# Attention, then two layers of experts: VectorE's first quotient placed ahead of its first maximum, and one halving of the sums of squares moved from GpSimd to VectorE

### Which function is being tuned?

```python
q_s, k_s = q * scale, k * scale                 # scale = 64 ** -0.25
def phi(x):
    h = einsum('bhsd,md->bhsm', x, omega) - sum(x * x, axis=-1) / 2
    return exp(h - max(h, axis=-1)) / sqrt(128)
q_p, k_p = phi(q_s), phi(k_s)
kv  = einsum('bhsm,bhsd->bhmd', k_p, v)
z   = sum(k_p, axis=2)
out = einsum('bhsm,bhmd->bhsd', q_p, kv) / (einsum('bhsm,bhm->bhs', q_p, z) + 1e-6)
x   = out as [2304 tokens, 512]                 # goes to the dense layer and the experts
```

### What was edited?

VectorE's `front` did the first quotient of unit i-1 between the first and second maximum of unit i+1; now it does all of it (denominator, reciprocal, divide) ahead of the first maximum, and the second quotient's denominator and reciprocal take the places of the first's. GpSimd halves the squares of a token and head down to 16 partial sums where it went on to 8 (multiplication and two additions a unit where there were three), and VectorE's `norms` sums 16 values for each of the 18 columns. The tile of partial sums is twice as large and lies elsewhere; `ve` is packed closer for it. The counts on the semaphores follow.

```diff
--- before.py
+++ after.py
@@ -94,7 +94,7 @@
     qkT = [at(f"qkT{a}", [P, T2, P], 18432 + 4608 * a) for a in range(2)]
     qfT = at("qfT", [P, RJ, P], 27648)
     kvz = at("kvz", [P, VW], 32256)
-    sq8 = [at(f"sq8{a}", [P, 2 * RJ, 8], 32800 + 576 * a) for a in range(2)]
+    sq16 = [at(f"sq16{a}", [P, 2 * RJ, HD // 4], 59008 + 1152 * a) for a in range(2)]
     om_r = at("om_r", [P, FEAT], 33952)
     om2 = at("om2", [P, FEAT], 34464)
     ssq = [at(f"ssq{a}", [P, 2 * RJ], 34976 + 96 * a) for a in range(2)]
@@ -102,7 +102,7 @@
     rec = at("rec", [P, RJ, 1], 35232)
     qk = [at("qk0", [P, 2 * RJ, HD], 36352), at("qk1", [P, 2 * RJ, HD], 63168)]
     stage = [at(f"stage{a}", [P, WCH], 40960 + 4096 * a) for a in range(2)]
-    ve = [at(f"ve{a}", [P, VROW], 53760 + 4704 * a) for a in range(2)]
+    ve = [at(f"ve{a}", [P, VROW], 53760 + 2624 * a) for a in range(2)]
     sqt = at("sqt", [P, 2 * RJ, HD], 49152)
     xs = at("xs", [P, RJ, 2, HD], 67776)
 
@@ -169,7 +169,7 @@
             if isinstance(i, int) and i == 2:
                 eng.wait_ge(g_s0, PG)
             else:
-                eng.wait_ge(g_sq, 4 * i - 11)
+                eng.wait_ge(g_sq, 3 * i - 8)
             eng.dma_start(qk[a][:, :, :].rearrange("p j d -> p (j d)"),
                           qk_n[bass.ds(i, 1), :, :].rearrange("i p r -> (i p) r")).then_inc(ld_qk[a], 16)
 
@@ -247,16 +247,15 @@
         def squares(i, n, a):
 
             need(eng, ld_qk[a], 16 * (n + a))
-            need(eng, g_sq, 4 * i - 4)
+            need(eng, g_sq, 3 * i - 3)
             eng.tensor_tensor(sqt[:, :, :], qk[a][:, :, :], qk[a][:, :, :], ALU.mult).then_inc(g_sq, 1)
             w = HD // 2
-            for s in range(2):
-                eng.wait_ge(g_sq, 4 * i - 3 + s)
-                eng.tensor_tensor(sqt[:, :, 0:w], sqt[:, :, 0:w], sqt[:, :, w:2 * w], ALU.add).then_inc(g_sq, 1)
-                w //= 2
-            eng.wait_ge(g_sq, 4 * i - 1)
+            eng.wait_ge(g_sq, 3 * i - 2)
+            eng.tensor_tensor(sqt[:, :, 0:w], sqt[:, :, 0:w], sqt[:, :, w:2 * w], ALU.add).then_inc(g_sq, 1)
+            w //= 2
+            eng.wait_ge(g_sq, 3 * i - 1)
             need(eng, v_sq, i - 1)
-            eng.tensor_tensor(sq8[a][:, :, :], sqt[:, :, 0:w], sqt[:, :, w:2 * w], ALU.add).then_inc(g_sq, 1)
+            eng.tensor_tensor(sq16[a][:, :, :], sqt[:, :, 0:w], sqt[:, :, w:2 * w], ALU.add).then_inc(g_sq, 1)
 
         def squares_first(g):
 
@@ -265,12 +264,11 @@
             t = slice(2 * GT * g, 2 * GT * (g + 1))
             eng.tensor_tensor(sqt[:, t, :], qk[1][:, t, :], qk[1][:, t, :], ALU.mult).then_inc(g_s1, 1)
             w = HD // 2
-            for s in range(2):
-                eng.wait_ge(g_s1, 4 * g + 1 + s)
-                eng.tensor_tensor(sqt[:, t, 0:w], sqt[:, t, 0:w], sqt[:, t, w:2 * w], ALU.add).then_inc(g_s1, 1)
-                w //= 2
-            eng.wait_ge(g_s1, 4 * g + 3)
-            eng.tensor_tensor(sq8[1][:, t, :], sqt[:, t, 0:w], sqt[:, t, w:2 * w], ALU.add).then_inc(g_s1, 1)
+            eng.wait_ge(g_s1, 3 * g + 1)
+            eng.tensor_tensor(sqt[:, t, 0:w], sqt[:, t, 0:w], sqt[:, t, w:2 * w], ALU.add).then_inc(g_s1, 1)
+            w //= 2
+            eng.wait_ge(g_s1, 3 * g + 2)
+            eng.tensor_tensor(sq16[1][:, t, :], sqt[:, t, 0:w], sqt[:, t, w:2 * w], ALU.add).then_inc(g_s1, 1)
 
         def low(i, n, a, chunk):
 
@@ -297,8 +295,8 @@
         for g in range(PG):
             squares_first(g)
 
-        eng.wait_ge(g_s1, 4 * PG)
-        eng.sem_inc(g_sq, 4)
+        eng.wait_ge(g_s1, 3 * PG)
+        eng.sem_inc(g_sq, 3)
         def pair(n):
             for a in range(2):
                 step(2 * n + a, n, a, made(2 * n + a - 1))
@@ -583,7 +581,7 @@
                 for a in range(2):
                     step(2 * n + a, n, a, False, chunk)
 
-        eng.wait_ge(g_sq, 4 * (UNITS - 2))
+        eng.wait_ge(g_sq, 3 * (UNITS - 2))
         eng.wait_ge(g_wl, NWIN + NWO)
         dense["split_h"](eng, 0, 0)
         step(UNITS - 2, UNITS // 2 - 1, 0, False)
@@ -595,8 +593,8 @@
         neg = -0.5 * float(HD) ** -0.5
 
         def norms(i, n, a):
-            eng.wait_ge(g_sq, 4 * i)
-            eng.tensor_reduce(ssq[a][:, :], sq8[a][:, :, :], AX.X, ALU.add).then_inc(v_sq, 1)
+            eng.wait_ge(g_sq, 3 * i)
+            eng.tensor_reduce(ssq[a][:, :], sq16[a][:, :, :], AX.X, ALU.add).then_inc(v_sq, 1)
 
         def group(i, a, g):
 
@@ -620,8 +618,8 @@
                     eng.sem_inc(v_sq, 1)
             elif isinstance(i, int) and i == 1:
                 t = slice(2 * GT * g, 2 * GT * (g + 1))
-                eng.wait_ge(g_s1, 4 * g + 4)
-                eng.tensor_reduce(sq, sq8[1][:, t, :], AX.X, ALU.add).then_inc(v_n1, 1)
+                eng.wait_ge(g_s1, 3 * g + 3)
+                eng.tensor_reduce(sq, sq16[1][:, t, :], AX.X, ALU.add).then_inc(v_n1, 1)
                 eng.wait_ge(v_n1, g + 1)
                 if g == PG - 1:
                     eng.sem_inc(v_sq, 1)
@@ -696,21 +694,20 @@
         def front(x, w):
 
 
+            if w:
+                denom(*w, 0)
+                invert(*w, 0)
+                divide(*w, 0)
             top(*x, 0)
             if w:
-                denom(*w, 0)
+                denom(*w, 1)
             if not isinstance(x[0], int) or x[0] > 1:
                 norms(*x)
             top_h(*x, 0)
             if w:
-                invert(*w, 0)
+                invert(*w, 1)
             shift(*x, 0)
-            if w:
-                denom(*w, 1)
             less(*x, 0)
-            if w:
-                divide(*w, 0)
-                invert(*w, 1)
             top(*x, 1)
             if w:
                 divide(*w, 1)
```

### What does the profiler show before the change?

The page is one execution under the profiler, slowest core; times in us unless marked ns, Lnnn a source line. Parts: engine busy times, 40 slices in busy tenths (PEclk is TensorE's granted clock), DMA queues, the critical chain, the costliest instruction groups (busy, mean ns, idle before and its releaser), DMA issues.

```text
span 763.1 us, 15613 instructions
## 1 busy us (share of the span) xinstructions
PE 743.9 (97%) x5614; PEld 662.1 (87%) x5615; DVE 342.5 (45%) x885; ACT 315.6 (41%) x699; POOL 345.8 (45%) x288
## 2 busy tenths in 40 slices
PE   7999999999999999999999999999999999999996
PEld 6888877888888888888888888999999999999996
DVE  6888786211133443335423446764852332232231
ACT  4999988322342223322241322454324325325220
POOL 7999991344222221222232222268627538438421
PEclk9999999999999999999999999999999999999999
DMA  8788760120050000200020000540173523521121
GB/s 315 256 286 297 250 204 2 43 56 14 1 221 0 1 1 2 108 0 0 0 108 3 1 1 0 199 165 28 39 260 113 187 62 123 159 62 31 31 63 33
DMA packets 26602, 71.04 MB, mean 93 GB/s; under 512 B 3248, under 2 KB 4656, under 8 KB 26432
## 3 DMA queue, kind: packets, MB, share of 16 engines
q1 hardware_dynamic: 22864, 59.87, 22.9%
q0 software_dynamic: 3264, 10.03, 4.4%
q10 hardware_dynamic: 432, 0.59, 0.2%
HBM read 56.85 MB, written 13.63 MB: 92 GB/s over the span
## 4 chain that ended last, share of the span: by engine, by line
PE 87%; DVE 6%; issue 3%; ACT 2%; POOL 0%; DVEq 0%; POOLq 0%; ACTq 0%
PE pj L859 26%; PE nm L1071 14%; PE pj L1528 8%; PE kv L1071 6%; PE tr L1071 6%; PE kv L1572 6%; PE nm L1572 6%; PE nm L1528 5%; PE pj L335 3%; DVE pj L613 1%; PE pj L1585 1%; PE nm L419 1%; PE tr L1524 1%; ACT feat L515 1%; DVE xs L672 1%
## 5 line engine op out<-in xcount | busy, mean ns | idle before, releaser
L1044 POOL TENSOR_TENSOR gl<-sg,gh 128x512 fp32r<-128x512 f32 (+1 forms) x80 | 94.8, 1184 | 285.8 <-ACT gh L881 285.8
L875 DVE TENSOR_TENSOR sg<-pj,sg 128x512 f32<-128x512 f32 (+1 forms) x80 | 51.0, 637 | 210.6 <-ACT sg L868 210.6
L868 ACT ACTIVATE sg<-pj 128x512 f32<-128x512 f32 (+1 forms) x80 | 44.2, 553 | 141.4 <-PE pj L859 141.3
L859 PE MATMUL pj<-xh,win_h 128*128 128x512 f32 x256 | 100.0, 391 | 0.5 <-DVE xl L903 0.5
L859 PE MATMUL pj<-xh,win_l 128*128 128x512 f32 x256 | 99.6, 389 | 0.0
L859 PE MATMUL pj<-xl,win_h 128*128 128x512 f32 x256 | 99.6, 389 | 0.0
L881 ACT ACTIVATE gh<-sg 128x512 fp32r<-128x512 f32 (+1 forms) x80 | 47.2, 590 | 100.1 <-PE tr L1071 61.1
L1005 DVE SCALAR_TENSOR_TENSOR raw<-pj,xT 128x512 f32<-128x512 f32 x96 | 62.5, 689 | 20.0 <-ACT pj L946 13.2
L1528 PE MATMUL pj<-xTh,W 128*128 128x288 f32 x320 | 71.3, 300 | 0.2 <-DVE xTl L1787 0.2
L1332 POOL TENSOR_TENSOR W<-wraw,W 128x1024 fp32r<-128x1024 f32 x28 | 66.3, 2399 | 8.2 <-ACT W L1328 8.2
L859 PEld LDWEIGHTS pj<-xh,win_h 128*128 128x128 f32 x256 | 48.1, 188 | 10.6 <-DVE xl L903 0.7
(11 more groups left out here) (309 smaller groups left out, 1764.4 us busy)
## 6 DMA issues: line engine op xcount, KB each, us to landing
wraw<-in_moe_w SPq DMA_DIRECT2D x7, 2048.0 KB, 10.8
qk<-in_qk_n SPq DMA_DIRECT2D x14, 576.0 KB, 5.7
qkT<-in_qk_t SPq DMA_DIRECT2D x14, 576.0 KB, 5.2
ve<-in_v_z SPq DMA_DIRECT2D x16, 325.0 KB, 4.5
y_rows<-ys SPq DMA_DIRECT2D x18, 256.0 KB, 2.3
stage<-in_moe_w_in SPq DMA_DIRECT2D x8, 512.0 KB, 4.9
y_early<-ys SPq DMA_DIRECT2D x16, 256.0 KB, 2.9
stage<-in_moe_w_out SPq DMA_DIRECT2D x4, 512.0 KB, 4.0
```

The source lines that it names most:

```text
L859: mm = eng.matmul(ph[f % 3][:, 0:tiles_of(n) * P], w[f // F1A][:, c, f % F1A, :], x[:, c, :], start=(c == 0 and w is win_h and x is bh), s ...
L875: eng.tensor_tensor(sg[f % 2][:, at], ph[f % 3][:, at], sg[f % 2][:, at], ALU.mult).then_inc(v_g, 1)
L1044: eng.tensor_tensor(gl[f % 3][:, at], sg[f % 2][:, at], gh[f % 3][:, at].bitcast(F32), ALU.subtract).then_inc(g_gl, 1)
```

### What were the times without the change?

| what | value |
|---|---|
| time, median of 3 runs | 764.62 us (764.08 to 764.82) |
| the profiled execution | 764.82 us, span 763.1 us |
| busy, 40 to 60 us: PE, DVE, ACT, POOL | 18.63, 16.77, 18.53, 18.84 us of 20 |
| start of every second third projection, on the chain that ended last | 29.84, 44.83, 59.83, 74.84, 90.05, 105.25 us |
| attention's last divide ahead of the first dense block | 126.87 us |
| maximum of a group, L613, DVE | 954 ns |
| denominator L660 and reciprocal L665, DVE | 159 and 176 ns |
| exponentials of three times 128 columns, ACT, L515 | 3 x 373 ns |
| sum of squares ready (L259 ends), then read (L599 starts) | 62.87 and 64.89; 70.19 and 72.04 us |
| granted clock of PE, all stretches | 1.00 |

### Faster or slower?

New time over old: 1.0019, so close to no change.

The changed kernel takes 766.25 us (median of 13 runs, 765.51 to 766.58) where the kernel before takes 764.74 us (764.08 to 765.31, 13 runs): ratio 1.0019, 95% interval 1.0012 to 1.0026. It is 1.5 us slower.

What follows compares the result with a forecast made beforehand. No engine alone was taken to pace attention: TensorE, ScalarE and VectorE release one another, 15.0 us a pair. Net 0.2 us a pair, 1.5 us over seven pairs, plus some tenths in the first units, gave 762.8 us (80% range 760.6 to 764.9).

Steps and rivals of the forecast that it cites:

- The sum's own cost: On VectorE's way to the first nb: summing 288 elements a partition instead of 144 takes 0.15 us more.
- the net: Attention, a pair of units: 0.4 to 0.5 us gained, 0.15 to 0.3 paid, leaving 0.2 us gained.
- The quotient's gain: Attention: TensorE no longer waits for the quotient (0.21 and 0.45 us), second exps start up to 0.16 us earlier.
- The odd unit's maximum: VectorE, 0.55 us idle: moved quotient delays the maximum about 0.35 us, unless the earlier second maximum nearly makes it up.
- Some tenths gained in the first units: Start of attention: some tenths of a us gained beyond the pairs' 1.5 us, as fewer waits overlap there.
- GpSimd's relief: GpSimd in attention: 0.49 us less work a unit, given no gain because GpSimd has slack.
- The other side: Units with 0.55 us idle: delayed maximum plus longer sum cost 0.3 us a pair, 767 us; chance of slower 0.12.

### Why the forecast of a small gain was wrong

The forecast was 762.8 us, 80% range 760.6 to 764.9; measured were 766.25 us, above that range.

The main cause: VectorE's sum of 16 instead of 8 partial sums takes 442 instead of 293 ns, and in each of 14 units it stands between the first maximum and nb, the bias that ScalarE's next exponentials wait for. In the pairs nothing absorbs it. With the sums changed alone the kernel took 766.43 us, 1.8 us more than before (ratio 1.0020), and a pair of units 15.29 us instead of 15.00. The same kernel with VectorE reading only 8 of the 16, and so with its sum back at 293 ns, took 764.40 us (0.9994). The whole change took 766.25 us against 764.74 (ratio 1.0019, 1.0012 to 1.0026).

In the traces, from the first maximum to the first dense matmul, the parts are: the sums alone +2.0 us, the quotient alone -0.4, the whole change +1.8. The 0.2 that is missing arises in the first four units and stays unexplained. The measured times of the two parts alone add up to 1.0009; that is under the 1.0019 of the whole, by no more than the three intervals allow.

- *The sum's own cost, 0.15 us each (right), counted as 0.15 to 0.3 us a pair (the upper end came, the net was worked out from less).* There are two units in a pair and both pay in full: 0.29 us a pair, and 2.0 us over the 14 units. The forecast named this stretch as the straight way to ScalarE's wait and then allowed for half of it to vanish.
- *The quotient's gain, 0.4 to 0.5 us a pair (too high).* This is the step that failed most. With the quotient moved alone a pair took 14.84 us, a gain of 0.16, and the kernel 764.00 us (0.9989, 0.9980 to 0.9998). Two things stand against the rest. First, TensorE did stop waiting for the quotient (2.9 us in 72), but the next turn then waited 2.8 us for kvz, ScalarE's copy of the product kv, which stands behind the exponentials that wait for nb; this is read from the traces, and no run prices it. The forecast took away a wait without asking for the next one on the same engine. Second, the odd unit.
- *The odd unit's maximum, with only 0.55 us idle ahead of 0.9 us of work, would be late by 0.35 us but for being nearly drawn forward (wrong).* Moved in odd units only, the quotient gained nothing (1.0003, 15.01 us a pair); moved in even units only, where VectorE was idle for 1.06 us, it gained 0.39 us from the even maximum to the odd one and the kernel 2.3 us (762.27 us, 0.9970). Moved in both, the odd maximum is 0.42 us later than it could be, and 0.19 us comes back behind it: -0.39 + 0.42 - 0.19 = -0.16 us.
- *Some tenths gained in the first units (wrong way).* In unit 2, the first that has a quotient, VectorE had no idle time at all ahead of the maximum. With the quotient alone moved, that maximum started 0.80 us later after the first one of the kernel than before, and 0.37 us of it was left in unit 4; with the whole change attention was 0.82 us late there. With the quotient moved everywhere but in unit 2 the kernel took 764.49 us (0.9995, 0.9987 to 1.0004), no less than with it moved everywhere; but GpSimd's squares of unit 2 were late in its trace, so the share of the start of the measured time is read from traces only.
- *GpSimd's relief is worth nothing (right).* With GpSimd relieved and VectorE summing only 8 of the 16 partial sums, so that its sum stayed at 293 ns, the kernel took 764.40 us (0.9994, 0.9985 to 1.0002) and a pair 14.99 us. The freed time turned into GpSimd's idle time, 1.7 to 6.4 us from 40 to 112 us. GpSimd was the busiest engine of the stage, 18.84 of 20 us. The Trainium skill, "Perfetto Trace Analysis", section "Identifying the Most-Contended Engine", says to optimize the engine with the highest occupancy first; the runs here disagree as long as VectorE's order stays, since that engine's result lay ready 2 us before it was read. With VectorE's sum ahead of the first maximum the relief did pay: 763.21 us (0.9984) with 8 sums, 761.69 us (0.9964) with 16.
- *The other side was named (767 us); a loss of over 0.2% had a chance of 0.12, a time within 0.2% one of 0.34.* The measured 1.0019 lies just inside the second. The mechanism named for the other side, a delayed maximum in the odd units and the longer sum together, is the one that came, less in size: 0.13 us a pair instead of 0.3, since the even unit's gain is real; the first four units then added 0.82 us.

A check of the main cause by dose: with the sum of 8 issued twice, which puts the next instruction 0.20 us later, the kernel took 2.5 us more (767.18 us, 1.0031). 0.15 us cost 1.8, 0.20 us cost 2.5; a pair grew by 0.29 and by 0.42 us. The match in the whole time is in part luck: in that run's trace VectorE also waited 0.86 us for GpSimd in unit 2. And by removal: the changed kernel with the sum moved ahead of the first maximum took 764.25 us (0.9995), by the ratios 1.8 us less than the change. With VectorE's sum of 16 ahead of everything and the quotient moved in even units only it took 761.16 us (0.9956), better than the kernel before and the change.

The Trainium skill, "VectorE: DVE Perf Modes", section "Rules for kernel authors", calls `tensor_reduce` the slowest operation of VectorE and expects no more than its 1x mode. That it is the slowest no run here shows. Its price grows with its length: 144 more elements cost 149 ns, 1.03 ns each.

### What carries over to other kernels?

Price each part of a change by the place where it stands in its engine's fixed order: the 0.15 us of VectorE's sum cost all of itself behind the maximum, and nothing that shows in a pair ahead of it (14.60 us with 16 sums, 14.59 with 8), where the operands lay ready and the engine was idle. When a change fills idle time, compare its length with the idle time of every kind of step in turn, and apply it only where it fits (even units 1.06 us, odd 0.55, the first none). When it takes away a wait, look for the next thing that the same engine will wait for before counting the gain.

### What did the runs show of the hardware?

- Two sums on VectorE with no wait between them started 0.20 us apart, though each is shown as 0.29 us long; the added instruction cost what it moved the next one's start by, not its length.
- GpSimd's addition with 288 elements out took 0.79 us and that with 144 took 0.49, so dropping the last halving saved 0.49 us a unit, while the 144 elements that it left to VectorE cost 0.15 us there.
- The start of the first maximum differed between profiled executions from 5.99 to 6.58 us, by when the first loads landed: VectorE's first instruction ended its wait for the load of omega at 3.36 us in the execution with 5.99, and at 3.77 in the kernel before with 6.54. The traces are therefore compared from that maximum on.
